# Splitting the first batch on GpSimd ahead of the hand-over, and gate logits as products of split parts

**Trace summary.** The page is one execution under the profiler, slowest core; times in us unless marked ns, Lnnn a source line. Parts: engine busy times, 40 slices in busy tenths (PEclk is TensorE's granted clock), DMA queues, the critical chain, the costliest instruction groups (busy, mean ns, idle before and its releaser), DMA issues.

```text
span 797.0 us, 15594 instructions
## 1 busy us (share of the span) xinstructions
PE 746.6 (94%) x4987; PEld 641.8 (81%) x4988; DVE 466.3 (59%) x1030; ACT 345.6 (43%) x750; POOL 199.5 (25%) x374
## 2 busy tenths in 40 slices
PE   4699999999799999999999988899999999999993
PEld 3588888888688997998988967688888888888772
DVE  6789998998537445435534556647364574645221
ACT  2478777877535044144134123444334434342110
POOL 4268888655310000000000002111212212112122
PEclk9999999999999999999999998899999999999997
DMA  6824333422000001001001049625344453311110
GB/s 164 241 59 93 74 77 87 94 66 54 24 2 1 1 1 60 0 0 59 0 0 59 1 165 343 238 65 223 117 170 171 159 211 140 138 42 42 31 51 13
DMA packets 80926, 70.45 MB, mean 88 GB/s; under 512 B 61352, under 2 KB 61352, under 8 KB 80842
## 3 DMA queue, kind: packets, MB, share of 16 engines
q1 hardware_dynamic: 76874, 58.52, 23.5%
q0 software_dynamic: 4000, 11.28, 4.2%
HBM read 59.72 MB, written 11.90 MB: 90 GB/s over the span
## 4 chain that ended last, share of the span: by engine, by line
PE 88%; DVE 3%; SPq 2%; DMA 2%; issue 2%; ACT 1%; PEldq 0%; POOL 0%; ACTq 0%; DVEq 0%; POOLq 0%
PE sbank L1173 25%; PE sbank L1793 11%; PE sbank L1795 10%; PE sbank L1794 10%; PE tbank L782 5%; PE sbank L811 3%; PE sbank L812 3%; PE obank L855 3%; PE obank L782 3%; PE obank L1230 2%; PE sbank L1163 2%; PE obank L861 2%; PE tbank L1778 1%; PE tbank L1818 1%; PE obank L1818 1%
## 5 line engine op out<-in xcount | busy, mean ns | idle before, releaser
L1793 PE MATMUL sbank<-w_high,xsT_h 128*128 x184 | 76.0, 413 | 2.2 <-DVE xsT_l L1714 1.7
L1573 POOL COPY gid<-slots 128x1 int32 (+1 forms) x25 | 7.3, 292 | 277.9 <-DVE slots L1459 268.1
L1585 POOL DMA_INDIRECT out_dram<-y,sid x22 | 22.3, 1012 | 211.5 <-DVE y L1754 211.5
L1284 DVE TENSOR_TENSOR w_low<-w_low,w_high (+1 forms) x64 | 74.0, 1217 | 0.4 <-ACT w_high L1654 0.4
L1795 PE MATMUL sbank<-w_low,xsT_h 128*128 x184 | 72.6, 395 | 0.0
L1794 PE MATMUL sbank<-w_high,xsT_l 128*128 x184 | 72.3, 393 | 0.0
L586 ACT ACTIVATE probs<-sbank,nmax 128x128 f32<-128x128 f32 (+3 forms) x128 | 67.3, 533 | 10.9 <-DVE nmax L688 10.5
L1793 PE MATMUL sbank<-w_high,hidT_h 128*128 x176 | 71.0, 404 | 0.1
L1654 ACT CAST w_high<-w_low (+1 forms) x64 | 62.3, 1054 | 17.3 <-SPq L1538 17.3
L811 PE MATMUL sbank<-k,q 128*128 128x256 f32 (+1 forms) x192 | 68.5, 369 | 0.8 <-ACT probs L586 0.8
L1795 PE MATMUL sbank<-w_low,hidT_h 128*128 x176 | 68.9, 392 | 0.0
(11 more groups left out here) (267 smaller groups left out, 1959.6 us busy)
## 6 DMA issues: line engine op xcount, KB each, us to landing
w_low<-in_moe_w_dram SPq DMA_DIRECT2D x16, 2048.0 KB, 13.9
k_raw<-in_k_dram SPq DMA_DIRECT2D x32, 128.0 KB, 2.5
q_raw<-in_q_dram SPq DMA_DIRECT2D x32, 128.0 KB, 2.5
v_raw<-in_v_dram SPq DMA_DIRECT2D x32, 128.0 KB, 2.3
x_dram<-x SPq DMA_DIRECT2D x4, 1024.0 KB, 4.4
win_raw<-in_moe_w_in_dram SPq DMA_DIRECT2D x1, 2048.0 KB, 8.4
wsg_raw<-in_moe_w_sg_dram SPq DMA_DIRECT2D x1, 1152.0 KB, 5.7
wout_raw<-in_moe_w_out_dram SPq DMA_DIRECT2D x1, 1024.0 KB, 10.7
```

What stands on the lines that cost most here:

```text
L1284: nc.vector.tensor_sub(w, w.bitcast(F32), piece(w_high, high_place, i).bitcast(F32)).then_inc(wlow_done, 1)
L1793: nc.tensor.matmul(dst, xh, wh, start=first, stop=False)
```

**Starting point.**

- median of 3 runs: 798.65 us (796.47 to 800.78)
- profiled execution: 798.76 us
- its span, first to last instruction: 797.0 us
- granted TensorE clock, mean: 0.983
- busy share of the span: PE 94%, DVE 59%, ACT 43%, POOL 25%
- attention: to about 216 us
- gated block: 216 to 466 us
- routing: 466 to 497 us
- experts: 497 to 797 us

**Reference program.**

```python
# gated block, x: [4, 576, 512]
h = gelu(x @ w_in)                      # 512 -> 1024
u, v = h[..., :512], h[..., 512:]
v_n = (v - mean(v)) / sqrt(var(v) + 1e-6) * g_ln
v_s = einsum('ts,bsd->btd', w_sg, v_n) + b_sg[None, :, None]
x2 = x + (u * v_s) @ w_out
# experts, on x2
logits = x2 @ w_gate                    # 512 -> 8
local_gate = sigmoid(x2 @ w_local)      # 512 -> 1
e[s] = argmax(logits[s]) if s == 0 or local_gate[s] < 0.5 else e[s - 1]
out = softmax(logits)[e] * (relu(x2 @ w1[e]) @ w2[e])
```

**Change tried.**

- **Batch 0.** GpSimd splits `xT` of batch 0 (`split_first_batch`, between `widen(14)` and `widen(15)`): cast and subtraction for each half, the low part of the last 64 tokens, and the zeros of `x_l`. For this `x_h` and `x_l` lie over the raw k and q tiles and the operands of head set 0, which are free by then. TensorE runs group 0 of `vees(0)` in round 17, behind `turn_probs(1, 1, 15)`, group 1 behind `turn_recips(15)`, and groups 2 to 4 behind `attend(15, 0)` without waiting for the last output. ScalarE's `x_high(0)` and DVE's `x_low(0)` go.
- **Logits.** ScalarE casts each of the eight parts of `x2T` to `x2T_h` (over `xT`, which is spent by then), DVE writes `x2T_l` (over `vn_l`); the gate weights are split once, side by side, as 18 columns. Per half of the tokens the logits are four matmuls with 18 columns of weights by `x2T_h` and four with 9 by `x2T_l`. The two parts of the result are summed by DVE after turning. In the loop the logits stand behind group 0 of `vees(b + 1)` instead of ahead of `tokens(b)`, and ScalarE copies them between GELUs; in the last batch half 0 stands inside `project`, half 1 behind two groups of tokens.
- **Casts.** `vn_h` slice m is cast beside group m + 2 of the u half, not m + 3.

```diff
@@ gpsimd, attention
+            def split_first_batch():
+                pool.wait_ge(widened, 3 * (PAIRS - 1))
+                pool.wait_ge(k_turned, PAIRS)
+                pool.wait_ge(tails_low, PAIRS)
+                pool.wait_ge(last_scored, PAIRS - 1)
+                for u in range(2):
+                    pool.wait_ge(x_left[u], KT)
+                for n, cols in enumerate((slice(0, HALF), slice(HALF, S))):
+                    nc.gpsimd.tensor_copy(x_h[:, :, cols], xT[:, 0:KT, cols]).then_inc(xh_done, 1)
+                    pool.wait_ge(xh_done, n + 1)
+                    nc.gpsimd.tensor_tensor(x_l[:, :, cols], xT[:, 0:KT, cols], x_h[:, :, cols].bitcast(F32),
+                                            ALU.subtract).then_inc(xl_done, 1)
+                nc.gpsimd.tensor_tensor(x_h[:, :, S:SP], xT[:, 0:KT, TAIL], x_h[:, :, TAIL].bitcast(F32),
+                                        ALU.subtract).then_inc(xl_done, 1)
+                nc.gpsimd.memset(x_l[:, :, S:SP].bitcast(F32), 0.0).then_inc(pads, 1)
...
                     widen(g - 2)
+                if m == PAIRS:
+                    split_first_batch()
@@ tensor, attention
                     turn_probs(1, 1, b)
+                    if b == PAIRS - 1:
+                        pe.wait_ge(weights_low, SHARES)
+                        for m in range(1, FULL):
+                            pe.wait_ge(exped[1][m], PAIRS)
+                        vees(pe, 0, -1, True, slice(0, 1))
...
                     turn_recips(b)
+                    if b == PAIRS - 1:
+                        vees(pe, 0, -1, True, slice(1, 2))
@@ scalar, gated block
-            def gelus(b):
+            def gelus(b, before=None):
...
-                    m = n - (2 * KT - ST)
-                    if m >= 0:
+                    if n == 2 * KT - 2 and before is not None:
+                        logits_out(before)
+                    m = n - (2 * KT - ST - 1)
+                    if 0 <= m < ST:
                         act.wait_ge(vn_done, ST * b + m + 1)
                         nc.scalar.copy(vn_h[0:rows_of[m], m, :], vn[0:rows_of[m], m, :]).then_inc(vnh_done, 1)
...
+            def x2_highs(b):
+                for n in range(2 * KT):
+                    m, cols = n % KT, halves[n // KT]
+                    act.wait_ge(proj_out, 2 * KT * b + n + 1)
+                    nc.scalar.copy(high_x2(b, m, cols), x2T[:, m, cols]).then_inc(x2_high, 1)
...
-            x_high(0)
+            act.wait_ge(misc_in, 48)
+            nc.scalar.copy(wgate_hl[:, :, 0:E + 1], wgate[:, :, :]).then_inc(gate_split, 1)
             gelus(0)
             with act.Fori(0, B - 1) as b:
                 act.wait_ge(vu_mm, VU * (b + 1))
                 x_high(b + 1)
                 gated_high(b)
-                gelus(b + 1)
+                x2_highs(b)
+                gelus(b + 1, b)
                 tokens_out(b)
             gated_high(B - 1)
+            x2_highs(B - 1)
+            logits_out(B - 1)
             tokens_out(B - 1)
@@ vector, gated block
+            def x2_rest(b, n):
+                m, cols = n % KT, halves[n // KT]
+                dve.wait_ge(x2_high, 2 * KT * b + n + 1)
+                nc.vector.tensor_sub(x2T_l[:, m, cols], x2T[:, m, cols], high_x2(b, m, cols).bitcast(F32)).then_inc(x2_low, 1)
...
                                             ALU.add).then_inc(proj_out, 1)
+                    if n >= 1:
+                        x2_rest(b, n - 1)
+                x2_rest(b, 2 * KT - 1)
@@ tensor, gated block
-                for n in range(2):
-                    for kk in range(KT):
-                        mm = nc.tensor.matmul(obank[0:E + 1, n, 0:HALF], wgate[:, kk, :], x2T[:, kk, halves[n]],
-                                              start=(kk == 0), stop=(kk == KT - 1))
-                    mm.then_inc(logits_mm, 1)
+            def logits(b, n):
+                pe.wait_ge(x2_low, 2 * KT * b + KT * (n + 1))
+                if n == 0:
+                    pe.wait_ge(logits_left, FROM + b)
+                for kk in range(KT):
+                    nc.tensor.matmul(obank[0:2 * (E + 1), n, 0:HALF], wgate_hl[:, kk, :], high_x2(b, kk, halves[n]),
+                                     start=(kk == 0), stop=False)
+                for kk in range(KT):
+                    mm = nc.tensor.matmul(obank[0:E + 1, n, 0:HALF], wgate_hl[:, kk, 0:E + 1], x2T_l[:, kk, halves[n]],
+                                          start=False, stop=(kk == KT - 1))
+                mm.then_inc(logits_mm, 1)
...
+            vees(pe, 0, -1, True, slice(2, ST))
             pe.wait_ge(x_left[0], PAIRS)
             pe.wait_ge(x_left[1], PAIRS)
-            pe.wait_ge(weights_low, SHARES)
+            yous(pe, 0, -1)
+            pe.wait_ge(gate_split, 2)
             pe.wait_ge(pads, 2)
-            vees(0, -1, first=True)
             with pe.Fori(0, B - 1) as b:
                 mix(b)
                 project(b)
-                vees(b + 1, b)
+                vees(pe, b + 1, b, groups=slice(0, 1))
+                logits(b, 0)
+                logits(b, 1)
+                vees(pe, b + 1, b, groups=slice(1, ST))
+                yous(pe, b + 1, b)
                 tokens(b)
             mix(B - 1)
-            project(B - 1)
-            tokens(B - 1)
+            project(B - 1, True)
+            turn_token(B - 1, 0)
+            turn_token(B - 1, 1)
+            logits(B - 1, 1)
+            tokens(B - 1, 2)
```

More of the change, by code:

```diff
@@ L401, in stand_alone, with before_of @@
             eng.sem_inc(waited, 1)
+        CONSTS = 6 + 9
+        MIX, PROJ, VEE, YOU = 0, 2 * KT, 4 * KT, 4 * KT + ST
+        GROUPS = YOU + 2 * KT
+        VU = ST + 2 * KT
+        halves = [slice(0, HALF), slice(HALF, S)]
+        def before_of(n, b):
+            m = n - 4 if n >= 4 else max(x for x in range(GROUPS) if x % 4 == n % 4)
+            if m < PROJ:
+                return gated, 2 * KT * b + m + 1
+            if m < VEE:
+                return proj_out, 2 * KT * b + m - PROJ + 1
+            return vu_out, VU * (b + 1 if n >= 4 else b) + m - VEE + 1
@@ new lines, in free, with vees @@
+        def free(pe, n, b):
+            what, value = before_of(n, b)
+            if not (isinstance(value, int) and value <= 0):
+                pe.wait_ge(what, value)
+        def vees(pe, b, step, first=False, groups=slice(0, ST)):
+            for m in range(ST)[groups]:
+                if m in (0, HALF // P):
+                    pe.wait_ge(xl_done, ((1 if m == 0 else 3) if first else 2 * b + (2 if m == 0 else 3)))
+                if not first or m >= 4:
+                    free(pe, VEE + m, step)
+                dst = sbank[:, (VEE + m) % 4, :]
+                if m < FULL:
+                    mm = split_product(pe, dst, [(x_h, x_l, win_h, win_l)] * KT,
+                                       slice(P * m, P * (m + 1)), slice(FF, FF2))
+                else:
+                    mm = both_parts(pe, dst, [(x_h, i, win_h, win_l) for i in range(KT)],
+                                    slice(P * m, P * (m + 1)), slice(FF, FF2), True)
+                mm.then_inc(vu_mm, 1)
@@ L403, in _, with yous @@
+        def yous(pe, b, step):
+            for n in range(2 * KT):
+                free(pe, YOU + n, step)
+                m = n % KT
+                split_product(pe, sbank[:, (YOU + n) % 4, 0:HALF], [(win_h, win_l, x_h, x_l)] * KT,
+                              slice(P * m, P * (m + 1)), halves[n // KT]).then_inc(vu_mm, 1)
         @block.sync
@@ new lines, in project @@
+                    if last and n == 2 * KT - 2:
+                        logits(b, 0)
[10 more added lines that the diff above has]
+                mm.then_inc(logits_mm, 1)
@@ L1245, in turn_logits, with tokens @@
+            def tokens(b, start=0):
+                for m in range(start, 2):
+                    turn_token(b, m)
+                turn_logits(b)
+                for m in range(2, ST):
+                    turn_token(b, m)
             def turn_logits(b):
```

171 lines of the change are left out of this document (80 added, 91 removed).

**Predicted.** TensorE, 88% of the chain, was taken as the bound, so time is won only where it waits, runs at half clock or does less. 6.4 + 1.6 + 5.6 + 1.4 = 15.0 off 798.65 gave 783.8 us; 8-in-10 range 779.5 to 789.5.

**Effect.** Change in run time: -1.5%.

| | before | after |
|---|---|---|
| median | 799.29 us (796.47 to 800.78, 4 runs) | 787.13 us (786.75 to 787.53, 4 runs) |
| profiled execution, its span | 798.76, 797.0 | 786.8, 784.5 |
| granted clock, mean | 0.983 | 0.985 |

The ratio is 0.9847, with a 95% interval of 0.9826 to 0.9868. The kernel is 12.2 us faster where 15.0 were forecast. Its time is 3.3 us above the forecast's value, 0.1 above its own range (781 to 787) and inside the range for 8 in 10 (779.5 to 789.5). As a ratio the forecast was 783.8 / 798.65 = 0.9814, which lies outside the interval.

The account below looks back on a forecast made before the run.

Parts of the forecast that it names:

- Split on GpSimd: Hand-over from attention to batch 0: splitting on GpSimd removes waits and lets `vees` start earlier, saving 6.4 us (5.0 to 6.8).
- 1.9 us of clock at this place: Hand-over to batch 0: part of the 6.4 us, 48 matmuls taking 12.77 us that cost 10.9 at 2.4 GHz.
- rival (c): GpSimd's queue: a long split delays `widen(15)`, and TensorE waits at `turn_recip_tail`; 2% for slower than before, 6% milder (787.5).
- my slack of 9.0 + 5.3: GpSimd's queue: how long the split, priced at 9.0 us, could last before delaying TensorE at `turn_recip_tail`.
- Casts: Before `mix(0)`: casting normalised rows a group earlier shortens TensorE's 1.91 us wait, saving 1.6 us (1.0 to 1.9).
- In the three turns nothing: Batch loop: the earlier casts save and lose nothing there, since 3.6 us of tokens cover the wait.
- Logits: Batch loop: split-product gate logits at 0.132 us a matmul take 2.12 instead of 3.98 us, saving 5.6 in three turns.
- Last batch: End of the last batch: logit halves placed inside `project` and behind tokens bring the routing forward, saving 1.4 us (0.5 to 1.6).
- the four steps: GpSimd split, earlier casts, split-product logits and last batch: 6.4 + 1.6 + 5.6 + 1.4 = 15.0 us saved.

Follow-up runs that it names:

- e11: Changed kernel padded so every large tensor has its old place within 512 bytes, as in the kernel before; 783.88 us, ratio 0.9813.
- e2: Kernel before with an unused tile of 32 bytes a partition, so its tiles start 32 bytes off a multiple of 64; 802.34 us, ratio 1.003.
- e10: Kernel before with `x_h`, `x_l` and all behind them in the first stage 128 bytes further up; 802.20 us, ratio 1.0036.
- e4: Changed kernel with the casts of the normalised rows back beside group m + 3; 791.12 us, ratio 0.989.
- e6: Kernel before with `x_h` and `x_l` moved to the end of the first stage's tensors, 203.6 KB instead of 129.9; 802.96 us, ratio 1.0036.
- e12: Kernel before with everything from gcol on 512 bytes further up; 799.55 us, ratio 0.9997.
- e5: Changed kernel with GpSimd making both casts and large subtractions of batch 0 once more ahead of the split; 791.57 us, ratio 0.9891.
- e9: Changed kernel with `x_h` and `x_l` 128 bytes further up, a multiple of 512 bytes from `win_h`; 787.55 us, ratio 0.9855.
- e8: Changed kernel with `x_h` and `x_l` at 161.1 KB of the partition instead of 206.9; 788.76 us, ratio 0.9849.
- e7: Changed kernel with logits at the same place made by four fp32 products a half instead of eight fp32r; 795.65 us, ratio 0.9943.

**Why the prediction was right, and where it missed.**

**Split on GpSimd.** Right in mechanism and nearly in size: 8.6 us long for 9.0 (a cast of 1152 columns took 1.15, not 1.33), `widen(15)` not delayed, no wait for `x_l`, clock 1.00, and 6.08 of 6.4 us. Most of the missing 0.3 is the pace of the 512-column products: e11, with the quick pace, has 21.09 us here, 0.25 less than the changed kernel. What I had called 1.9 us of clock at this place is not tied to it. Six profiled executions have a wait of over 1.8 us at the hand-over, at `mix(0)` or at both, and a granted clock below 1.00 followed at the hand-over in three (0.58 in before, e2 and e10), at `mix(0)` in two (0.66 in e4 and e6), and at neither in e12:

```profile
218.80:222.90 4.10, 4.08 (x18) 3.39 (x19) 1.79 (x3) 1.44 (x2) 2.26 (x8) 1.00 0.01 4
```

e12 makes the 48 products in 11.16 us, so the lower clock cost the kernel before 1.6 us and not 1.9. Without it the step is worth 4.7: e12 has 25.82 us from `attend(14, 0)` to the u half, e11 21.09.

**Port lock, rival (c).** By the Trainium skill, "SBUF — State Buffer", section "SBUF: two separate sides", a DVE instruction in a two-port mode and a GpSimd instruction exclude each other. In e5 the trace agrees, with 0.33 instead of 0.17 us until GpSimd's cast ended. The price of a long split was nearly as I put it: e5's lasts 16.5 us (202.03 to 218.5), by my slack of 9.0 + 5.3 that costs 2.2, and the wait measured 2.64. But that is luck: the instruction that waits is not `turn_recip_tail`. It is group 0 of `vees`, whose slack of 5.4 us I had not set against the queue, and its delay then covers that of `widen(15)`.

**Casts.** The wait at `mix(0)` fell from 1.91 to 0.50 us, which is for ScalarE's last GELU now, as it frees the bank: 1.4 of 1.6. "In the three turns nothing" holds of the old order alone. With the logits gone from between the u half and the tokens, e4 shows 0.35 a turn without the moved casts. It also shows 1.5 us of clock at `mix(0)`, a loss that I had booked on the hand-over alone. No execution lost it at both places, so the sum counts it once, as it should, in the executions that lose it at all.

**Logits.** 0.132 per matmul and 2.11 per batch, as forecast; nothing is left for the addresses to have cost. Two terms of about a quarter of a microsecond each I had not priced, and they cancel: the tokens' part of a turn went from 3.62 to 3.38, of which 0.15 is in the eight products right behind the float32 logits (1.02 to 0.87), and the slower 512-column products cost 0.28 (0.18 in the 36, 0.05 each in group 0 and group 4). Turns came to 59.06, 59.05 and 58.70 where I had 59.0.

**Last batch.** 1.2 of 1.4; TensorE waited 0.6 each for the last `x2T_l` and the copy of the logits.

**What failed** is the one thing that the sum does not hold: it took the stages that the diff does not touch, attention above all, and the pace of the 512-column products as fixed. Two things moved. The 288 bytes for `wgate_hl` shifted every tensor behind them, and with the new order of attention's tiles they put these at other places within 512 bytes; that cost about 2 us by the end of attention. Laying `x_h` over the raw k and q tiles changed its place and its distance from `win_h`, and that cost 1.1 us in the products; by either rule the 288 bytes have no part in it, since without them the distance stays 148864 and `x_h` would start at a multiple of 256. I had read both in the diff and given neither a price.

With the places restored (e11) the ratio is 0.9813, and 0.9813 x 798.65 = 783.7; the forecast was 783.8. In its profile the four steps give 6.33, 1.41, 6.06 and 1.23 us where I had 6.4, 1.6, 5.6 and 1.4: 15.0 in all. So the working of the steps holds, and the forecast for the kernel as written missed by what the places cost. That the total fits to 0.1 is partly luck: it counts 1.6 us of clock that not every execution loses (e12 is the kernel before, moved, and did not), and what the steps missed up and down cancels.

**What stays open.** e6 and e10 are 3.2 and 2.9 us slower than before, of which the pace explains 1.0 to 1.3; attention did not end late in their profiles, and 2.5 and 1.3 us more than before lie in routing and experts. Why the clock fell at the hand-over, at `mix(0)` or at neither is open, as is whether the distance or `x_h`'s own place sets the pace. The experts take 297.0 to 297.4 us in some profiles and 298.4 to 298.8 in others (297.9 in e10), and no edit here sorts them. Whether k, q and v or the weights' raw tiles are the ones whose place matters to the DMAs was not taken apart.

**What to carry to other kernels.**

When an edit adds a small tensor or lays one over others, see what else it moves: pad it so that all keep their place within 512 bytes, and then measure the edit. Two waits 29 us apart can share one loss of clock, so removing one of them may win less, and removing both more, than the rows at each say. When a helper's work is moved to a queue with slack, compute the slack of its first consumer too, not only of what stands behind it in the queue.

**What the runs showed of the hardware.**

- The pace of float32r matmuls with 512 columns switched with the place of the weights: 0.227 to 0.228 us for each where `x_h` lay a multiple of 512 bytes from `win_h` (72192 and, in e9 and e11, 148992), 0.232 to 0.233 where the distance left 128 (e8, e10), 384 (changed kernel) or 480 (e6). The start of `x_h` within 256 bytes sorts them as well. Products of 288 columns stayed at 0.132 in all, though they read the same tensors.
- The same DMAs took 52.2 to 52.8% of 16 engines over 40 us in the five kernels with attention's tiles at their old places within 512 bytes and 54.1 to 55.6% in the nine others, and a shift of 32 bytes alone made the kernel before 2.4 us slower, one of 512 bytes 0.
- Float32 matmuls ahead of float32r ones made the stretch behind them 0.2 us longer (e7).
- A wait of TensorE of 1.9 us was followed by a granted clock of 0.66 in e4 and e6 and of 1.00 in the kernel before, where the wait of 3.4 us, 29 us earlier, had been followed by 0.58. In e12 the same two waits were followed by 1.00 both times, and in e5 so was one of 2.64. A fall cost 1.5 to 1.6 us.
